# The last block of each unit gathers its sums ahead and is scattered plainly; weight differences are fetched at the head of the unit

## The edit

The five gathers of `u_diff` for a unit are issued at the head of that unit instead of at the end of the unit before it, and ScalarE's exponential and VectorE's `unit_weigh` move behind the low parts of the next weights. After the scatters of blocks 0 and 1, POOL waits until block 1's scatter has landed and gathers the sums of the last block's rows from `out` into block 1's buffer; VectorE adds them in `unit_finish` of the last block, and that block's scatter writes plainly instead of accumulating. The scatter of block 2 is put between the gathers of blocks 3 and 4 of the next unit. In expert 0, the gather of sums from the zeroed `out` (`gather_acc`) is gone, with the addition of them.

```diff
@@ finish of a block of expert 0 (VectorE)
-                dve.wait_ge(acc_in, 16 * (g + 1))
-                nc.vector.scalar_tensor_tensor(out=res[:], in0=eO, scalar=e_all[:, bass.ds(g, 1)], in1=acc[:],
-                                               op0=ALU.mult, op1=ALU.add).then_inc(res_done, 1)
+                if not (isinstance(g, int) and g == 0):
+                    dve.wait_ge(scattered, 16 * g)
+                nc.vector.tensor_scalar(res[:], eO, e_all[:, bass.ds(g, 1)], None, ALU.mult).then_inc(res_done, 1)
@@ unit on ScalarE
                 unit_h(u, 0)
-                unit_exps(u)
                 unit_x(u, 1)
                 unit_parts(u, e, first_u, (0, 1))
+                unit_exps(u)
                 unit_h(u, 1)
@@ unit_finish (VectorE)
                 if j < UB_A:
                     dve.wait_ge(u_clear, u + 1)
+                elif j == UB - 1:
+                    dve.wait_ge(u_sum, 16 * u + 16)
+                    nc.vector.scalar_tensor_tensor(out=u_acc[b][0:R], in0=psO2[b][0:R], scalar=u_w[0:R, bass.ds(UB * u + j, 1)],
+                                                   in1=u_acc[b][0:R], op0=ALU.mult, op1=ALU.add).then_inc(u_done, 1)
+                    return
                 else:
                     dve.wait_ge(u_sent[b], 16 * buffer_uses(u, j) - 16)
@@ unit on VectorE
                 unit_turn(u, 1)
-                unit_weigh(u, at_col)
                 unit_low_x(u, 1)
                 unit_parts(u, e, first_u, (0, 1))
+                unit_weigh(u, at_col)
                 for j in summed(0):
                     unit_finish(u, j)
@@ unit_diffs and unit_scatter (POOL)
-            def unit_diffs():
+            def unit_diffs(at_col, steps):
+                nc.gpsimd.tensor_copy(idx_d, diff_idx[:, bass.ds(at_col - SLOTC, UB)]).then_inc(u_ix, 1)
+                pool.wait_ge(u_ix, steps)
                 for j in range(UB):
...
-                                             bounds_check=most, oob_is_err=False, compute_op=ALU.add
+                                             bounds_check=most, oob_is_err=False, compute_op=ALU.bypass if j == UB - 1 else ALU.add
@@ unit on POOL
+                unit_diffs(at_col, steps + 1)
                 nc.gpsimd.tensor_copy(idx_out[:], sidx[:, bass.ds(at_col, UB)]).then_inc(u_ix, 1)
...
                 for j in summed(0):
                     unit_scatter(u, j)
+                pool.wait_ge(u_sent[1], 16 * sent_by(u, 1) + 16)
+                pool.sem_inc(dma_turn, 1)
+                nc.gpsimd.indirect_dma_start(u_acc[1], None, out, bass.IndirectOffsetOnAxis(idx_out[:, UB - 1:UB], 0),
+                                             bounds_check=most, oob_is_err=False).then_inc(u_sum, 16)
                 pool.wait_ge(u_turned, UB * u + UB)
+                unit_indices(1, next_col, steps + 4)
+                unit_pieces(UB_A, idx_ub, 0)
+                unit_scatter(u, UB_A - 1)
+                unit_pieces(UB_A + 1, idx_ub, 1)
+                unit_scatter(u, UB_A)
+                unit_scatter(u, UB_A + 1)
                 pool.wait_ge(u_wexp, u + 1)
-                unit_indices(1, next_col, steps + 3)
-                for j in gathered(1):
-                    unit_pieces(j, idx_ub, j - UB_A)
-                unit_diffs()
-                for j in summed(1):
-                    unit_scatter(u, j)
                 for b in range(UB_A):
                     pool.wait_ge(u_sent[b], ...)
                 pool.sem_inc(u_clear, 1)
```

More of the change, by code:

```diff
@@ L207, in program @@
         h_row = at(g2_at, "h_row", [P, F2])
-        acc = at(g2_at + 4 * F2, "acc", [P, DM])
-        assert 4 * (F2 + DM) <= 16 * TT
+        assert 4 * F2 <= 16 * TT
         res = at(gate_at, "res", [P, DM])
@@ L289, in program @@
         skip = early_f[:, 4 * EARLY:4 * EARLY + 1]
-        early_i = sb("early_i", [P, 2 * EARLY + 2], I32)
+        early_i = sb("early_i", [P, 2 * EARLY + 1], I32)
         early_at = early_i[:, 0:2 * EARLY].rearrange("p (r c) -> p r c", r=2)
-        idx_a, idx_s = (early_i[:, 2 * EARLY + k:2 * EARLY + k + 1] for k in range(2))
+        idx_s = early_i[:, 2 * EARLY:2 * EARLY + 1]
         NG = UNITS_MAX + 1
@@ L377, in program @@
         e_in = sem("e_in"); weight_step = sem("weight_step"); x_read = sem("x_read"); early_rows = sem("early_rows")
-        ia = sem("ia"); iss = sem("iss"); acc_in = sem("acc_in"); scattered = sem("scattered")
+        iss = sem("iss"); scattered = sem("scattered")
         tx_done = sem("tx_done"); x_hi = sem("x_hi"); x_lo = sem("x_lo"); x_sent = sem("x_sent")
@@ L385, in program @@
         u_sent = [sem(f"u_sent{i}") for i in range(UB_A)]
-        u_wstep = sem("u_wstep"); u_done = sem("u_done"); u_clear = sem("u_clear"); u_ix = sem("u_ix")
+        u_wstep = sem("u_wstep"); u_done = sem("u_done"); u_clear = sem("u_clear"); u_sum = sem("u_sum"); u_ix = sem("u_ix")
         u_turned = sem("u_turned"); named = sem("named"); spread = sem("spread"); pieces_known = sem("pieces_known")
@@ L441, in buffer_uses, with sent_by @@
             return 2 * u + j // UB_A + 1 if j % UB_A < UB - UB_A else u + 1
+        def sent_by(u, b):
+            return 2 * u if b < UB - UB_A else u
         def unit_weights(e):
@@ L1921, in gather_x, with index_scatter @@
                                              ).then_inc(x_in, 16)
[L1923 to L1930, removed]
+            def index_scatter(g):
                 if not (isinstance(g, int) and g == 0):
                     pool.wait_ge(scattered, 16 * g)
[L1933 to L1937, removed]
                 nc.gpsimd.tensor_copy(idx_s, slots(1, g)).then_inc(iss, 1)
@@ L1964, in unit_indices @@
                 blocks = gathered(piece)
-                if piece == 1:
-                    nc.gpsimd.tensor_copy(idx_d, diff_idx[:, bass.ds(at_col - SLOTC, UB)])
                 nc.gpsimd.tensor_copy((idx_ua, idx_ub)[piece][:],
@@ L1980, in unit_scatter @@
                 nc.gpsimd.indirect_dma_start(out, bass.IndirectOffsetOnAxis(idx_out[:, j:j + 1], 0), u_acc[j % UB_A], None,
-                                             bounds_check=most, oob_is_err=False, compute_op=ALU.add
+                                             bounds_check=most, oob_is_err=False, compute_op=ALU.bypass if j == UB - 1 else ALU.add
                                              ).then_inc(u_sent[j % UB_A], 16)
             def unit(u):
-                steps = 3 * u + 2
+                steps = 4 * u + 2
                 at_col, next_col = unit_col(pool, u), unit_col(pool, u + 1)
+                unit_diffs(at_col, steps + 1)
                 nc.gpsimd.tensor_copy(idx_out[:], sidx[:, bass.ds(at_col, UB)]).then_inc(u_ix, 1)
-                pool.wait_ge(u_ix, steps + 1)
+                pool.wait_ge(u_ix, steps + 2)
                 pool.wait_ge(u_turned, UB * u + UB - UB_A)
-                unit_indices(0, next_col, steps + 2)
+                unit_indices(0, next_col, steps + 3)
                 for j in gathered(0):
@@ L1994, in unit @@
                     unit_scatter(u, j)
+                pool.wait_ge(u_sent[1], 16 * sent_by(u, 1) + 16)
+                pool.sem_inc(dma_turn, 1)
+                nc.gpsimd.indirect_dma_start(u_acc[1], None, out, bass.IndirectOffsetOnAxis(idx_out[:, UB - 1:UB], 0),
+                                             bounds_check=most, oob_is_err=False).then_inc(u_sum, 16)
                 pool.wait_ge(u_turned, UB * u + UB)
-                pool.wait_ge(u_wexp, u + 1)
-                unit_indices(1, next_col, steps + 3)
-                for j in gathered(1):
-                    unit_pieces(j, idx_ub, j - UB_A)
-                unit_diffs()
-                for j in summed(1):
-                    unit_scatter(u, j)
+                unit_indices(1, next_col, steps + 4)
[4 more added lines that the diff above has]
+                unit_scatter(u, UB_A + 1)
+                pool.wait_ge(u_wexp, u + 1)
                 for b in range(UB_A):
-                    pool.wait_ge(u_sent[b], 16 * buffer_uses(u, b + UB_A if b < UB - UB_A else b))
+                    pool.wait_ge(u_sent[b], 16 * sent_by(u + 1, b))
                 pool.sem_inc(u_clear, 1)
@@ L2025, in _ @@
             gather_x(1)
-            pool.wait_ge(l2_done, FC * NTT)
-            gather_acc(0)
+            pool.wait_ge(out_zero, 16 * (NB + 1))
             pool.wait_ge(x_read, 2)
@@ L2048, in _ @@
                 if g + 2 > EARLY:
-                    index_acc(g)
                     unit_row(1)
-                gather_acc(g, g + 2 > EARLY)
-                if g + 2 > EARLY:
                     unit_row(2)
@@ L2058, in _ @@
                 scatter(g - 1)
-                gather_acc(g)
             scatter(last)
@@ L2076, in _ @@
                 pool.wait_ge(u_in[b], 16 * QUAD * uses - 16 * (QUAD - 1))
-            pool.wait_ge(u_din, 16 * UB * end_u + 16 * UB)
+            pool.wait_ge(u_din, 16 * UB * end_u)
 def kernel(q, k, v, moe_w_in, moe_w_out, moe2_w_gate, moe2_w_noise, moe2_noise, moe2_w1, moe2_w2):
```

## The computation

```python
h = x @ w_in
x = (h * np.cos(h)) @ w_out                       # 2304 x 512
noisy_logits = x @ w_gate + np.log1p(np.exp(x @ w_noise)) * noise
top2 = np.argpartition(-noisy_logits, 2, axis=1)[:, :2]
top2_w = ...                                      # softmax over the two
for e in range(E):                                # E = 8
    for k in range(2):
        mask = top2[:, k] == e
        h = np.maximum(x[mask] @ w1[e], 0.0)
        out[mask] += top2_w[mask, k, None] * (h @ w2[e])
```

## The kernel as it stood

| | |
|---|---|
| median of 3 runs | 1014.76 us (1014.11 to 1015.28) |
| the profiled execution | 1015.22 us, span 1013.5 us |
| TensorE busy | 982.5 us, 97% of the span |
| VectorE busy | 598.0 us, 59% |
| ScalarE busy | 445.7 us, 44% |
| GpSimd busy | 506.7 us, 50% |
| mean granted TensorE clock | 0.991 of full speed |

### Its profile

How to read it: one execution, slowest core, us unless ns; L and a number is a source line. 1 busy time by engine, 2 the same in 40 slices (tenths; PEclk the granted TensorE clock), 3 DMA queues, 4 the chain that set the end, 5 groups by cost and what they waited for, 6 DMA issues and landing times. The chain is left out here.

```text
span 1013.5 us, 17696 instructions
## 1 busy us (share of the span) xinstructions
PE 982.5 (97%) x6068; PEld 865.4 (85%) x6068; DVE 598.0 (59%) x1202; ACT 445.7 (44%) x1060; POOL 506.7 (50%) x455
## 2 busy tenths in 40 slices
PE   7999999999999999999999999899999999999994
PEld 5888888889889888898888878799898989899893
DVE  4888776576576586576675843535454545455330
ACT  5988665454454534544547322313232323333110
POOL 2666796222222222222222457766757676767676
PEclk9999999999999999999999999999999999999997
DMA  9877445000000000006106241453544444534323
GB/s 194 187 177 171 115 148 210 32 2 1 31 1 31 0 1 31 1 0 163 36 14 235 97 159 36 132 133 115 128 129 133 124 137 115 136 64 121 48 54 49
DMA packets 106419, 93.54 MB, mean 92 GB/s; under 512 B 77111, under 2 KB 78231, under 8 KB 106352
## 3 DMA queue, kind: packets, MB, share of 16 engines
q1 hardware_dynamic: 88864, 67.41, 22.5%
q0 software_dynamic: 12656, 24.07, 12.0%
q10 hardware_dynamic: 4832, 1.18, 0.7%
HBM read 72.57 MB, written 21.10 MB: 92 GB/s over the span
## 5 line engine op out<-in xcount | busy, mean ns | idle before, releaser
L1895 POOL TENSOR_TENSOR g_lo<-gate,g_hi 128x384 fp32r<-128x384 f32 x95 | 98.1, 1033 | 277.4 <-ACT g_hi L1153 277.4
L1218 ACT ACTIVATE uh_hi<-ps 128x306 fp32r<-128x306 f32 (+1 forms) x112 | 47.8, 427 | 239.5 <-PE ps L158 239.5
L156 PE MATMUL ps<-ux_hi,w_lo 128*128 128x306 f32 (+1 forms) x448 | 136.6, 305 | 3.4 <-DVE uh_lo L1618 3.3
L157 PE MATMUL ps<-ux_lo,w_hi 128*128 128x306 f32 (+1 forms) x448 | 137.3, 306 | 0.0
L158 PE MATMUL ps<-ux_hi,w_hi 128*128 128x306 f32 (+1 forms) x448 | 136.7, 305 | 0.0
L1618 DVE SCALAR_TENSOR_TENSOR uh_lo<-ps,uh_hi 128x306 fp32r<-128x306 f32 (+1 forms) x112 | 53.2, 476 | 137.8 <-ACT uh_hi L1218 137.8
L156 PE MATMUL ps<-x_hi,w_lo 128*128 128x384 f32 x384 | 133.8, 348 | 0.2
L158 PE MATMUL ps<-x_hi,w_hi 128*128 128x384 f32 x384 | 129.5, 337 | 0.0
L157 PE MATMUL ps<-x_lo,w_hi 128*128 128x384 f32 x384 | 129.2, 337 | 0.0
L156 PE MATMUL ps<-w_hi,g_lo 128*128 128x512 f32 x288 | 113.9, 396 | 0.5 <-DVE g_lo L1564 0.5
L158 PE MATMUL ps<-w_hi,g_hi 128*128 128x512 f32 x288 | 113.7, 395 | 0.0
(11 more groups left out here) (238 smaller groups left out, 2114.4 us busy)
## 6 DMA issues: line engine op xcount, KB each, us to landing
xT<-in_w SPq DMA_DIRECT2D x30, 1024.0 KB, 5.8
out<-table SPq DMA_DIRECT2D x18, 256.0 KB, 3.8
y_rows<-y_sb SPq DMA_DIRECT2D x6, 768.0 KB, 3.5
y_sb<-in_w_out SPq DMA_DIRECT2D x16, 256.0 KB, 3.6
q_raw<-in_q SPq DMA_DIRECT2D x40, 96.0 KB, 3.3
k_raw<-in_k SPq DMA_DIRECT2D x30, 96.0 KB, 2.6
w_raw<-in_w_in SPq DMA_DIRECT2D x4, 512.0 KB, 5.6
v_near<-in_v SPq DMA_DIRECT2D x8, 256.0 KB, 3.5
```

What stands on the lines that cost most here:

```text
L156: nc.tensor.matmul(psum, s_lo, m_hi, start=start, stop=False)
L157: nc.tensor.matmul(psum, s_hi, m_lo, start=False, stop=False)
L1218: nc.scalar.activation(u_h[0][:, f, piece_at[piece]], psH[:, f % 2, 0:PIECE[piece]], ACT.Relu).then_inc(u_hhi, 1)
L1895: nc.gpsimd.tensor_tensor(g2[1][:, f % 2, :], gate[:, f % 2, :], g2[0][:, f % 2, :], ALU.subtract).then_inc(glo_done, 1)
```

## A guess before measuring

GpSimd's queue was taken to become the units' pace: 27 us over five or six units plus 8 us stall, less 6.5 and 3.3 us, gives 26 us, to about 1041 us, range 1023 to 1054.

## Timing with the edit

Run time went up by 1.6%.

The kernel after the change takes 1031.56 us (median of 4 runs, 1029.3 to 1035.36), before 1015.02 us beside it: ratio 1.0156, 95% interval 1.0133 to 1.0179. It is slower by 16.5 us; the profiled execution's span grew by 14.1 us, from 1013.5 to 1027.6 us.

The account below looks back on a forecast made before the run.

Parts of the forecast that it names:

- GpSimd's queue has no slack, and what is added to it becomes the pace: One unit of GpSimd's queue takes 54.9 us, nearly TensorE's 55 us, idle only 5.7 us; the period becomes the queue's.
- TensorE's second piece stalls behind the late differences: Differences, asked for about 20 us into a unit, come 9 us later; TensorE's second piece, starting about 25 us in, stalls.
- The queue's unit grows from 55 to 59 or 61 us; 5 times 5.5 us, and 8 us at first: GpSimd's unit gains 5.5 us wait, 1.3 us gather, 1 us index copy; about 8 us TensorE stall when it first lags.
- 1.5 us come back at the unit's end: At each unit's end in GpSimd's queue, about 1.5 us may return: block 3's scatter issued earlier, last scatter plain.
- Without the five dead gathers the tail loses 6.5 us: In the last unit's tail, five dead weight gathers of 1.3 us each disappear, saving 6.5 us.
- TensorE's 3.3 us wait in the first unit goes away: In the first unit, the change should take away TensorE's wait of 3.3 us.
- Expert 0 without sums frees little: In expert 0, dropping the gathered sums frees little, as TensorE hardly waits there; no size in us given.
- The alternative that it named: If block 1's scatter wait is hidden, TensorE keeps 55 us, only tail and first-unit gains remain: near 1006 us; faster 0.09.

## Looking back

### Why the prediction was right, and where its terms were off

Main cause: the wait of GpSimd's queue (POOL in the rows) until the scatter of a unit's second block, block 1, has landed, put in so that the sums for the last block could be gathered into block 1's buffer. It stood in a queue that had no slack: one unit of it took 55.9 us before, beside 55 us of TensorE. The seven waits take 31.4 us, and with the sums gathered into a buffer of their own, and no gather, addition or scatter taken away, the kernel took 1006.0 us instead of 1031.6 us, 1.1% faster than before the change.

- *GpSimd's queue has no slack, and what is added to it becomes the pace.* Right, and shown twice. Without the wait the slowdown vanishes. With the weight differences put back into the unit before, and the wait kept, TensorE was done at 1004.3 us, and the kernel still took 1028.6 us, as the queue ran on for 22 us alone, five dead gathers of differences among them.
- *TensorE's second piece stalls behind the late differences.* Right as the way in which the queue's lateness reaches TensorE: 20.7 us of waits in seven units, the longest 5.4 us. It is not the cause by itself: with the differences as late in the order, but no sums gathered, the kernel took 1011.5 us and TensorE waited for 7.2 us.
- *The queue's unit grows from 55 to 59 or 61 us; 5 times 5.5 us, and 8 us at first.* This is the mis-sized term. The unit grew from 55.9 to 59.1 us on average, 3.3 us and not 5.5, six times: 19.7 us in place of 35. The baseline of 54.9 us was read from one unit; six take 55.9 us each. The new wait was 4.5 us (31.4 us over seven) and not 5.5. The lower of the two forecasts for the unit, 59 us if the index copies no longer meet VectorE's weight work, is the one that came, and the reason given shows in the rows: above the 0.19 us that one takes alone, the copies lost 18.2 us in six units before and 7.6 us after, 1.8 us less in each. The sum went by the upper one. TensorE's stall in the second unit, the 8 us, was 4.7 us.
- *1.5 us come back at the unit's end.* About right: the plain scatter is issued in 1.03 to 1.04 us against 1.57 us, and the six waits at the unit's end sum to 28.4 us against 35.6 us before, 1.2 us less in each.
- *Without the five dead gathers the tail loses 6.5 us.* Too much: from VectorE's last block to the kernel's end it lost 3.8 us (14.9 us before, 11.2 us after). Before, only three of the five stood behind that block (issued from 999.03 to 1002.63 us); after the change the queue is so late that three dead gathers of rows stand there instead (issued from 1016.91 to 1020.50 us).
- *TensorE's 3.3 us wait in the first unit goes away.* Wrong by most of it: 2.1 us stayed, now behind the differences.
- *Expert 0 without sums frees little.* Right: alone it is worth 1.6 us (ratio 0.9985).

In all the prediction had 26 us, against 16.5 us measured. The alternative that it named, about 1006 us if the wait were hidden, is what the kernel with a buffer of its own measured, 1006.0 us. Part of that agreement is chance: of the two gains that it counted, the tail's came (42.9 us from the last copy of output indices to the end, against 50.0 us before), while TensorE still waited for 2.0 us of the 3.3 us in the first unit.

What TensorE lost is somewhat more than its waits: from the first low part of the first unit to the last block's finish the units took 410.8 us after and 388.8 us before, 22.0 us more, of which 17.4 us are waits (20.7 less 3.3). The prediction had no term for the rest, 4.6 us. Most of it is the lower clock behind some of the waits, told below: some 10.6 us of work at half clock after against 3.5 us before, by estimate 3.5 us.

The Trainium skill's page "DMA: Bandwidth & Descriptors", section "Anatomy of one DMA — SWDGE (gpsimd) path", gives a DMA from GpSimd about 2.0 us of fixed cost plus its bytes over 436 KB per us; for a block of 122 x 2 KB that would be an estimate of 2.6 us. The trace of before shows 5.1 us to landing for the accumulating scatters (its median) and 2.4 us for the small gathers; for the scatters the measurement decides, and a wait sized by the page would have come out at 2.6 us where 4.5 us were measured.

### What to carry to other kernels

Before an instruction queue is given a wait, count the queue's whole period, waits for landing included, beside that of the engine that seems to bound the kernel: GpSimd was 50% busy and yet had nothing to spare. A wait put into a shared in-order queue only to reuse a buffer cost 4.2 to 4.9 us in every round here; 2 KB per partition elsewhere took it away. Where a dependency is moved within such a queue, the stall of the engine that waits for it moves with it; the end follows the whole length of the queue, its rounds and its tail. With the differences put back, TensorE's waits were halved (20.7 to 10.2 us) and six rounds were 10.0 us shorter, but 7.6 us more of tail took most of that back.

### What the runs showed of the hardware

Behind some of its stalls TensorE ran at half its clock for a while. The windows behind the 5.37 us stall of the kernel after (start:end, length, busy us (x instructions) of TensorE's products and weight loads, VectorE, ScalarE and GpSimd, granted clock, DMA share, GB/s):

```profile
932.00:934.00 2.00, 2.00 (x8) 2.00 (x9) 0.23 (x1) 0.00 (x0) 1.57 (x2) 0.50 0.25 66
934.00:936.00 2.00, 2.00 (x10) 2.00 (x9) 0.19 (x1) 0.42 (x1) 1.51 (x2) 0.50 0.24 61
936.00:938.00 2.00, 2.00 (x16) 2.00 (x15) 0.41 (x2) 0.42 (x1) 1.47 (x2) 0.98 0.18 45
```

The granted clock was 0.50 (1.2 GHz) for about 4 us, with 18 products where 32 fit at 0.98 to 1.00: by estimate 1.7 us on top of the stall. The stalls of 4.7 and 3.8 us in the second and third units were followed by 3 to 3.5 us at 0.50 as well. The length of the stall alone does not tell which: that of 3.4 us in the fourth unit was followed by 1.00, that of 3.25 us in the kernel before by some 3.5 us at 0.50, and that of 2.0 us in the first unit of the kernel with late differences and no sums gathered by some 3.5 us at 0.50. With the sums in a buffer of their own no stall was longer than 2.0 us, and the clock stayed at 1.00 through all the units.

An accumulating scatter of one block occupied GpSimd for 1.56 to 1.64 us, and the plain one of the same size for 1.02 to 1.04 us.

GpSimd's instructions grew while VectorE subtracted two SBUF operands for the low weights, here in the kernel after:

```profile
949.17 4.49 DVE L1659 TENSOR_TENSOR w_lo<-xT,w_hi 128x2048 fp32r<-128x2048 f32 x2 [0.80 <-ACT w_hi L1231]
```

Beside it an index copy that takes 0.19 us alone took 1.99 us (at 949.52 us), and a gather that takes 1.00 us took 2.22 us (at 952.37 us). In that kernel's units all sixteen gathers that took more than 1.2 us overlapped such a subtraction. The Trainium skill's "GPSIMD Engine Reference" says in its table of properties that the SBUF interfaces are shared with VectorE, with contention for instructions that have two SBUF inputs. The trace agrees, and gives the size.
